# A routed two-layer network after a Fourier transform: where TensorE turns the tokens, and the pass order of layer 2

## The chip, the cores and the metric

The kernel runs on one core of a Trainium2 chip. The metric is the device time of one launch in microseconds (us). TensorE's granted clock has two levels here, 1.2 and 2.4 GHz; 1.00 in a view of stretches is 2.4.

## The reference

```
X = real(fft(fft(x, axis=1), axis=2)); x: (8, 3072, 256), then seen as (24576, 256)
layer 1: logits = cosine of x with 8 expert embeddings / tau
layer 2: logits = x @ w_gate
both:    e = argmax(logits);  g = softmax(logits)[e]
         out = g * (relu(x @ w1[e]) @ w2[e]);  w1: 256 -> 1024, w2: 1024 -> 256
```

## The kernel before

One program does everything in four stages: the transform with the routing of layer 1 (to about 480 us), the experts of layer 1 with the routing of layer 2 beside them, a table of tiles, and the experts of layer 2. The change lies in the two expert stages, which the loop `for m in range(2)` writes with the same code (m = 0 is layer 1, tensors named m0_..., m = 1 is layer 2).

**Tiles.** Routing has sorted the tokens by expert into records in device memory. A tile is 256 tokens of one expert; each layer has 103. They are worked in groups of four (j = 0 to 3): a first group, a loop on every engine that runs 24 times, and a last group of three tiles.

**Precision.** Every fp32 product is done in three passes of TensorE: high with high (4-byte operands in the type fp32r, lines 1157 and 1200), and two 2-byte passes, low with high and high with low (lines 1164 and 1166 for the up-projection, 1207 and 1209 for the down-projection). All have 256 moving columns and a 128x128 stationary operand. `top_half` reads the upper two bytes of a 4-byte value as bf16.

**One tile on TensorE.** The up-projection fills four PSUM banks of 512 columns, with 12 passes each. The down-projection has 48 passes into one bank. Both are written in two orders, by layer: in layer 1 a bank has its four 4-byte passes and then eight 2-byte passes that alternate (the down-projection 16, then 32); in layer 2 every two 4-byte passes are followed by their four 2-byte ones. `body` runs, for tile j of a group: up(j+1), in layer 1 five small matmuls for the ranks of the routing (line 1231 on, 8 columns each), turn_x(j+2), down(j). turn_x is four transposes of 128x128 fp32 blocks of the token tile into the PSUM bank xbank (line 1136).

**The other engines.** They are in order, and semaphores join them.
- ScalarE: rounds each up bank with relu (line 1084), then, after the four banks, copies xbank to xT_high (line 1078), and scales the down-projection's result (line 1115).
- VectorE: makes the low halves of the hidden values, bank by bank (line 967), after the fourth bank the low half xT_low of the turned tokens (line 956), and in layer 1 also 16 dot products a tile for the next gate (line 979, four behind each bank), the router's small steps (lines 1003 to 1035) and once in a group a split of weights (line 1059).
- SyncE issues the loads of tokens and weights; GpSimd scatters the results.

**What sets the order.** The code of each engine is written out by hand. up(j) waits for xT_ready of tile j, which line 956 gives, and for hT_ready of the bank that it overwrites.

Of the kernel before, what the change touches and what calls it, by code (L numbers as in the profile page):

```python
# [6 lines left out]
P = 128  # L7
# [43 lines left out]
def transform_and_experts(nc, x, emb, tau, weights, w_gate, fmat, rowmat, fullmat, tokens, ident_in, tri_in,  # L51
# [141 lines left out]
    with ctx:  # L193
# [581 lines left out]
        for m in range(2):  # L775
            with ExitStack() as sm:
# [4 lines left out]
                xT_high = sb(name + "xT_high", [P, 2, TILE], f32r, sm)  # L781
                xT_low = sb(name + "xT_low", [P, 2, TILE], bf16, sm)
# [165 lines left out]
                def _(dve):  # L948
# [3 lines left out]
                    def low_x(g, j):  # L952
# [3 lines left out]
                        nc.vector.tensor_tensor(xT_low[:], xbank[:].rearrange("p (c t) -> p c t", c=2), xT_high[:].bitcast(f32),  # L956
# [118 lines left out]
                def _(act):  # L1075
                    def turn_x(t):
                        act.wait_ge(x_turned, t + 1)
                        nc.scalar.activation(xT_high[:].rearrange("p c t -> p (c t)"), xbank[:], ACT.Copy).then_inc(xT_high_done, 1)  # L1078

                    def relu(g, j):  # L1080

                        for i in range(4):
# [10 lines left out]
                    turn_x(0)  # L1093
                    relu(0, 0)
                    turn_x(1)
# [28 lines left out]
                def _(pe):  # L1124
# [4 lines left out]
                    def turn_x(g, j):  # L1129

                        pe.wait_ge(x_in[j % 4], (g + j // 4) * 16 + 16)
                        if not (isinstance(g, int) and g == 0 and j == 0):
                            pe.wait_ge(xT_ready, g * 4 + j)
                        for c in range(2):
                            for s in range(2):
                                last = nc.tensor.transpose(xbank[:, c * TILE + s * P:c * TILE + (s + 1) * P],  # L1136
                                                           xt[:, j % 4, s, c * P:(c + 1) * P], ident[:])
                        last.then_inc(x_turned, 1)

                    def up(g, j, banks):  # L1140
# [9 lines left out]
                        for i in banks:  # L1150
# [3 lines left out]
                            def big(f, c):  # L1154
                                at = c * FF + f * P
                                h = hbank[i][:, (f % 2) * TILE:(f % 2 + 1) * TILE]
                                nc.tensor.matmul(h, up_high[:, j % 2, at:at + P], xT_high[:, c, :],  # L1157
                                                 start=(c == 0 and f % 2 == 0), stop=False, skip_group_check=True)

                            def small(f, c, part):  # L1160
                                at = c * FF + f * P
                                h = hbank[i][:, (f % 2) * TILE:(f % 2 + 1) * TILE]
                                if part == 0:
                                    return nc.tensor.matmul(h, top_half(up_high[:, j % 2, at:at + P]), xT_low[:, c, :],  # L1164
                                                            start=False, stop=False, skip_group_check=True)
                                return nc.tensor.matmul(h, up_low[:, j % 2, at:at + P], top_half(xT_high[:, c, :]),  # L1166
# [170 lines left out]
```

## Time and profile before

| | |
|---|---|
| median of 3 runs | 3011.88 us (3009.49 to 3012.14) |
| profiled execution | 3010.11 us, of which the span 3008.3 us |
| busy: TensorE, weight loads, VectorE, ScalarE, GpSimd | 91%, 80%, 63%, 35%, 21% |
| mean granted clock of TensorE | 0.96 of 2.4 GHz |

The page lists busy time for each engine: PE is TensorE's matmuls, PEld its weight loads (which run beside matmuls), DVE VectorE, ACT ScalarE. A matmul's row starts when it is issued, so the time that one pass costs is read from start to start, not from its length, which holds a latency of the pipeline too. In the timeline, neighbouring instructions of one line are one row (x4), with the length of all four.

### The profile page before, as it was taken

Reading aid. Unit: us, or ns where it says so; the run is one execution under the profiler, and the core shown is the slowest. Engines: PE = TensorE matmul, PEld = TensorE weight load, DVE = VectorE, ACT = ScalarE, POOL = GpSimd, SP = SyncE. Lnnn points to the kernel's source line nnn. Section 1 sums busy time; section 2 is a strip of 40 time slices with the busy share of each in tenths; the row PEclk is TensorE's granted clock in tenths of the full one; section 3 lists DMA queues with packets and bytes.
Section 4 is the critical chain, followed back from the end, with each engine's and each line's share of the span. In section 5 each row is a group of like instructions: output and inputs, shape, how many; then the busy total and the mean of one; then the engine's idle time right before and its main releaser. Section 6 shows DMA issues by size and latency. Waiting matters only on the chain. (4 is left out here: it accounts for less than half of the span.)

```text
span 3008.3 us, 81536 instructions
## 1 busy us (share of the span) xinstructions
PE 2726.5 (91%) x22933; PEld 2411.4 (80%) x22934; DVE 1894.7 (63%) x7285; ACT 1038.5 (35%) x2269; POOL 643.9 (21%) x620
## 2 busy tenths in 40 slices
PE   5666662999999999999999959999999999999998
PEld 4665662888888888888888848888888888888886
DVE  8898873789898989989898962332323232322322
ACT  3545442333333333333333313333333332333332
POOL 0455454011111111111111111111111111111111
PEclk9888885999999999999999979999999999999999
DMA  8576455333424242423232251222211311221210
GB/s 277 169 231 216 164 170 176 111 112 115 134 86 153 72 153 65 136 88 111 91 116 88 67 196 44 89 73 94 89 62 49 102 49 42 89 84 44 89 42 21
DMA packets 194629, 327.71 MB, mean 109 GB/s; under 512 B 21652, under 2 KB 137633, under 8 KB 188066
## 3 DMA queue, kind: packets, MB, share of 16 engines
q1 hardware_dynamic: 165474, 250.25, 26.1%
q0 software_dynamic: 28992, 75.94, 7.1%
q14 instruction: 141, 1.16, 0.1%
q8 instruction: 22, 0.36, 0.1%
HBM read 779.66 MB, written 135.23 MB: 304 GB/s over the span
## 5 line engine op out<-in xcount | busy, mean ns | idle before, releaser
L967 DVE SCALAR_TENSOR_TENSOR m_hT_low<-m_hbank,m_hT_high 128x512 bf16<-128x512 f32 x824 | 567.3, 689 | 959.0 <-ACT m_hT_high L1084 950.0
L1157 PE MATMUL m_hbank<-m_xT_high,up_high 128*128 128x256 f32 x3296 | 696.7, 313 | 29.1 <-DVE m_xT_low L956 26.5
L1164 PE MATMUL m_hbank<-m_xT_low,up_high 128*128 128x256 bf16 x3296 | 718.7, 277 | 0.0
L1084 ACT ACTIVATE m_hT_high<-m_hbank 128x512 fp32r<-128x512 f32 x824 | 492.5, 598 | 649.5 <-PE m_hbank L1166 649.5
L1166 PE MATMUL m_hbank<-m_xT_high,up_low 128*128 128x256 bf16 x3296 | 713.0, 276 | 0.0
L1207 PE MATMUL m_ybank<-ring_high,m_hT_low 128*128 x3296 | 703.9, 279 | 0.0
L1209 PE MATMUL m_ybank<-ring_low,m_hT_high 128*128 x3296 | 684.9, 270 | 0.0
L1200 PE MATMUL m_ybank<-ring_high,m_hT_high 128*128 x3296 | 618.9, 305 | 1.2 <-issue 1.2
L979 DVE SCALAR_TENSOR_TENSOR m_product<-m_yr,m_gates 128x256 f32<-128x256 f32 x1648 | 598.0, 418 | 0.2 <-ACT m_yr L1115 0.2
L1157 PEld LDWEIGHTS m_hbank<-m_xT_high,up_high 128*128 128x128 f32 x3296 | 471.8, 189 | 68.7 <-DVE m_hT_low L967 26.5
L1115 ACT ACTIVATE m_yr<-m_ybank,m_meta 128x256 f32<-128x256 f32 x412 | 173.2, 471 | 988.7 <-PE m_ybank L1209 988.7
L1200 PEld LDWEIGHTS m_ybank<-ring_high,m_hT_high 128*128 128x128 f32 x3296 | 449.8, 189 | 10.4 <-issue 1.6
L940 POOL DMA_INDIRECT records<-m_yr,m_idx x206 | 216.1, 1049 | 1049.4 <-DVE m_first L1015 914.4
L940 POOL DMA_INDIRECT out<-m_yr,m_idx x206 | 200.9, 975 | 1027.2 <-ACT m_yr L1115 993.9
L1209 PEld LDWEIGHTS m_ybank<-ring_low,m_hT_high 128*128 128x128 bf16 x3296 | 317.7, 96 | 47.8
L1166 PEld LDWEIGHTS m_hbank<-m_xT_high,up_low 128*128 128x128 bf16 x3296 | 322.0, 98 | 41.2
L1164 PEld LDWEIGHTS m_hbank<-m_xT_low,up_high 128*128 128x128 bf16 x3296 | 255.4, 98 | 69.4
L1207 PEld LDWEIGHTS m_ybank<-ring_high,m_hT_low 128*128 128x128 bf16 x3296 | 252.3, 97 | 70.5
L406 POOL DMA_INDIRECT records<-yrec,dest x192 | 225.5, 1175 | 277.6 <-issue 143.0
L635 PE MATMUL vbank<-fm,arena 128*128 128x256 f32 x352 | 123.1, 436 | 75.4 <-DVE arena L492 75.4
L1136 PE MATMUL m_xbank<-ident,m_xt 128*128 128x128 f32 x824 | 127.9, 278 | 65.8 <-DMA m_xt<-records 65.8
L956 DVE TENSOR_TENSOR m_xT_low<-m_xbank,m_xT_high 128x512 bf16<-128x512 f32 x206 | 140.0, 680 | 43.9 <-ACT m_xT_high L1078 43.9
(186 smaller groups left out, 2196.3 us busy)
## 6 DMA issues: line engine op xcount, KB each, us to landing
ring_high<-w_high SPq DMA_DIRECT2D x212, 1024.0 KB, 8.8
up_high<-w_high SPq DMA_DIRECT2D x208, 1024.0 KB, 6.8
ring_low<-w_low SPq DMA_DIRECT2D x212, 512.0 KB, 10.2
up_low<-w_low SPq DMA_DIRECT2D x208, 512.0 KB, 8.3
m_xt<-records SPq DMA_DIRECT2D x208, 258.0 KB, 3.0
m_raw<-in_weights SPq DMA_DIRECT2D x24, 698.0 KB, 6.0
w_high<-m_high SPq DMA_DIRECT2D x24, 698.0 KB, 4.6
raw<-in_weights SPq DMA_DIRECT2D x64, 256.0 KB, 4.5
```

What stands on the lines that cost most here:

```text
L406: pool.indirect_dma_start(records[0], bass.IndirectOffsetOnAxis(dest[:, s:s + 1], 0), yrec[:, s, :], None, bounds_check=ROWS - 1, oob_is_e ...
L940: pool.indirect_dma_start(target, bass.IndirectOffsetOnAxis(idx[:, j, s:s + 1], 0), yr[:, j, s, 0:width], None, bounds_check=bound, oob_is ...
L967: nc.vector.scalar_tensor_tensor(hT_low[:, j % 2, 2 * i:2 * i + 2, :], hbank[i][:].rearrange("p (c t) -> p c t", c=2), 0.0, hT_high[:, j % ...
L979: nc.vector.scalar_tensor_tensor(product[:, n % 4, :], yr[:, j % 4, s, 0:DIM], 1.0, gates[:, e, :], ALU.mult, ALU.mult, accum_out=logits2[ ...
L1084: nc.scalar.activation(hT_high[:, j % 2, 2 * i:2 * i + 2, :], hbank[i][:].rearrange("p (c t) -> p c t", c=2), ACT.Relu).then_inc(hT_high_d ...
L1115: y = nc.scalar.activation(yr[:, j, s, 0:DIM], ybank[:, s * DIM:(s + 1) * DIM], ACT.Copy, scale=meta[:, j, s, 0:1])
L1157: nc.tensor.matmul(h, up_high[:, j % 2, at:at + P], xT_high[:, c, :], start=(c == 0 and f % 2 == 0), stop=False, skip_group_check=True)
L1164: return nc.tensor.matmul(h, top_half(up_high[:, j % 2, at:at + P]), xT_low[:, c, :], start=False, stop=False, skip_group_check=True)
L1166: return nc.tensor.matmul(h, up_low[:, j % 2, at:at + P], top_half(xT_high[:, c, :]), start=False, stop=(c == 1), skip_group_check=True)
L1200: nc.tensor.matmul(y, hT_high[:, j % 2, c, s * P:(s + 1) * P], ring_high[:, bass.ds(slot + c * DIM, DIM)], start=(c == 0 and s == 0), stop ...
L1207: return nc.tensor.matmul(y, hT_low[:, j % 2, c, s * P:(s + 1) * P], top_half(ring_high[:, cols]), start=False, stop=False, skip_group_che ...
L1209: return nc.tensor.matmul(y, top_half(hT_high[:, j % 2, c, s * P:(s + 1) * P]), ring_low[:, cols], start=False, stop=(c == FC - 1), skip_g ...
```

## The change

1. **Transposes.** The four transposes of tile j+2 no longer stand in a block ahead of down(j). They stand singly in the first bank of up(j+1): its eight 2-byte passes are four pairs, and one transpose stands between the two passes of each pair. The wait for the tokens' load stands ahead of the first pair.
2. **Two buffers.** xT_high and xT_low have two buffers, used in turn by tiles. ScalarE copies xbank to xT_high after the second bank's relu, not after the fourth. VectorE's order of work is as it was.
3. **Order of passes.** Layer 2 has, in both projections, the order that layer 1 had: all 4-byte passes of a bank (or of the down-projection), then the 2-byte passes in alternation. Layer 1 keeps its order of passes.

The diff, cut:

```
-                xT_high = sb(name + "xT_high", [P, 2, TILE], f32r, sm)
-                xT_low = sb(name + "xT_low", [P, 2, TILE], bf16, sm)
+                xT_high = sb(name + "xT_high", [P, 2, 2, TILE], f32r, sm)
+                xT_low = sb(name + "xT_low", [P, 2, 2, TILE], bf16, sm)
...
 ScalarE:
-                                relu(g, j + 1)
+                                relu(g, j + 1, range(2))
+                            if not (last and j >= 1):
+                                turn_x(g, j + 2)
+                            if not (last and j == 2):
+                                relu(g, j + 1, range(2, 4))
                             if m == 0 and not (first and j < 2):
                                 exp(g * 4 + (j - 2))
-                            if not (last and j >= 1):
-                                turn_x(g * 4 + (j + 2))
...
 TensorE:
+                    def turn_block(j, n):
+                        c, s = n // 2, n % 2
+                        return nc.tensor.transpose(xbank[:, c * TILE + s * P:c * TILE + (s + 1) * P],
+                                                   xt[:, j % 4, s, c * P:(c + 1) * P], ident[:])
...
+                            for f, c, h, at in pieces:
+                                nc.tensor.matmul(h, up_high[:, j % 2, at:at + P], xT_high[:, j % 2, c, :], start=(f == 2 * i and c == 0),
+                                                 stop=False, skip_group_check=True)
+                            if turns and i == 0:
+                                pe.wait_ge(x_in[(j + 1) % 4], (g + (j + 1) // 4) * 16 + 16)
+                            for n, (f, c, h, at) in enumerate(pieces):
+                                nc.tensor.matmul(h, top_half(up_high[:, j % 2, at:at + P]), xT_low[:, j % 2, c, :], start=False,
+                                                 stop=False, skip_group_check=True)
+                                if turns and i == 0:
+                                    turned = turn_block(j + 1, n)
+                                last = nc.tensor.matmul(h, up_low[:, j % 2, at:at + P], top_half(xT_high[:, j % 2, c, :]), start=False,
+                                                        stop=(c == 1), skip_group_check=True)
+                            if turns and i == 0:
+                                turned.then_inc(x_turned, 1)
                             last.then_inc(h_ready, 1)
...
-                        if m == 0:
-                            for s in range(2):
-                                for c in range(FC):
-                                    big(s, c)
...
-                        else:
-                            for c in range(FC):
-                                for s in range(2):
-                                    big(s, c)
-                                for part in range(2):
-                                    for s in range(2):
-                                        last = small(s, c, part)
+                        for s, c, y, rows, cols in pieces:
+                            nc.tensor.matmul(y, hT_high[:, j % 2, c, rows], ring_high[:, cols], start=(s == 0 and c == 0), stop=False,
+                                             skip_group_check=True)
+                        for s, c, y, rows, cols in pieces:
+                            nc.tensor.matmul(y, hT_low[:, j % 2, c, rows], top_half(ring_high[:, cols]), start=False, stop=False,
+                                             skip_group_check=True)
+                            last = nc.tensor.matmul(y, top_half(hT_high[:, j % 2, c, rows]), ring_low[:, cols], start=False,
+                                                    stop=(c == FC - 1), skip_group_check=True)
...
-                                up(g, j + 1, range(4))
+                                up(g, j + 1, range(4), not (last and j >= 1))
                             if m == 0 and not (first and j < 2):
                                 ranks(g, j - 2)
-                            if not (last and j >= 1):
-                                turn_x(g, j + 2)
                             down(g, j, slots[j])
```

In the rows of order below, the changed kernel's lines are 1155 (4-byte pass of up), 1161 and 1165 (its 2-byte passes), 1134 (transposes), 1187 (4-byte pass of down); ISA rows are address steps of the engine's own.

TensorE before, layer 1, first tile of the first group: the end of the fourth bank of up, and what follows.

```order
L1157 MATMUL m_hbank<-m_xT_high,up_high 128x256 [waits m0_hT_ready]
L1157 MATMUL m_hbank<-m_xT_high,up_high 128x256 x3
L1164 MATMUL m_hbank<-m_xT_low,up_high 128x256
L1166 MATMUL m_hbank<-m_xT_high,up_low 128x256
...
L1136 MATMUL m_xbank<-ident,m_xt 128x128 [waits m0_xT_ready,m0_x_in2]
L1136 MATMUL m_xbank<-ident,m_xt 128x128 x3
L1200 ISA [waits m0_hT_ready,w_first0_0]
L1200 MATMUL m_ybank<-ring_high,m_hT_high 128x256
```

TensorE now, the first bank of the same up.

```order
L1155 MATMUL m_hbank<-m_xT_high,up_high 128x256 [waits m0_hT_ready,m0_up_in1,m0_xT_ready]
L1155 MATMUL m_hbank<-m_xT_high,up_high 128x256 x3
L1161 MATMUL m_hbank<-m_xT_low,up_high 128x256 [waits m0_x_in2]
L1134 MATMUL m_xbank<-ident,m_xt 128x128
L1165 MATMUL m_hbank<-m_xT_high,up_low 128x256
L1161 MATMUL m_hbank<-m_xT_low,up_high 128x256
L1134 MATMUL m_xbank<-ident,m_xt 128x128
L1165 MATMUL m_hbank<-m_xT_high,up_low 128x256
```

The four transposes have moved from behind the fourth bank into the first, each with a 2-byte pass on either side, and the wait for the tokens (x_in) with them.

TensorE before, layer 2, one bank of up.

```order
L1157 MATMUL m_hbank<-m_xT_high,up_high 128x256 [waits m1_hT_ready]
L1157 MATMUL m_hbank<-m_xT_high,up_high 128x256
L1164 MATMUL m_hbank<-m_xT_low,up_high 128x256 x2
L1166 MATMUL m_hbank<-m_xT_high,up_low 128x256 x2
L1157 MATMUL m_hbank<-m_xT_high,up_high 128x256 x2
L1164 MATMUL m_hbank<-m_xT_low,up_high 128x256 x2
L1166 MATMUL m_hbank<-m_xT_high,up_low 128x256 x2
```

TensorE now, layer 2, the second bank of up.

```order
L1155 MATMUL m_hbank<-m_xT_high,up_high 128x256 [waits m1_hT_ready]
L1155 MATMUL m_hbank<-m_xT_high,up_high 128x256 x3
L1161 MATMUL m_hbank<-m_xT_low,up_high 128x256
L1165 MATMUL m_hbank<-m_xT_high,up_low 128x256
L1161 MATMUL m_hbank<-m_xT_low,up_high 128x256
L1165 MATMUL m_hbank<-m_xT_high,up_low 128x256
```

Each bank goes from 4-byte to 2-byte passes once, not twice.

ScalarE before, in the loop of layer 1, one tile.

```order
L1084 ACTIVATE m_hT_high<-m_hbank 128x512 [waits m0_h_ready]
L1083 REGISTER_ALU
L1084 ACTIVATE m_hT_high<-m_hbank 128x512 [waits m0_h_ready]
L1083 REGISTER_ALU
L1084 ACTIVATE m_hT_high<-m_hbank 128x512 [waits m0_h_ready]
L1083 REGISTER_ALU
L1084 ACTIVATE m_hT_high<-m_hbank 128x512 [waits m0_h_ready]
L1088 ISA
L1089 ACTIVATE m_exp<-m_shift 128x16 [waits m0_route]
L1077 REGISTER_ALU
L1078 ACTIVATE m_xT_high<-m_xbank 128x512 [waits m0_x_turned]
```

ScalarE now, the same.

```order
L1084 ACTIVATE m_hT_high<-m_hbank 128x512 [waits m0_h_ready]
L1083 REGISTER_ALU
L1084 ACTIVATE m_hT_high<-m_hbank 128x512 [waits m0_h_ready]
L1077 ISA
L1078 ACTIVATE m_xT_high<-m_xbank 128x512 [waits m0_x_turned]
L1083 REGISTER_ALU
L1084 ACTIVATE m_hT_high<-m_hbank 128x512 [waits m0_h_ready]
L1083 REGISTER_ALU
L1084 ACTIVATE m_hT_high<-m_hbank 128x512 [waits m0_h_ready]
L1088 ISA
L1089 ACTIVATE m_exp<-m_shift 128x16 [waits m0_route]
```

The copy of the turned tokens (line 1078) has moved from behind four relus and the router's exp to between the second and third relu.

## Rows read from the trace of the kernel before

**Rows 1.** Stretches of layers 1 and 2: busy PE, PEld, DVE, ACT, POOL; clock, DMA, GB/s.

```profile
1000.00:1500.00 500.00, 489.73 (x4383) 436.28 (x4380) 450.12 (x2293) 172.19 (x345) 86.20 (x83) 1.00 0.32 106
...
1900.00:2400.00 500.00, 499.72 (x4290) 437.46 (x4289) 150.01 (x298) 159.91 (x301) 83.86 (x86) 1.00 0.25 82
```

**Rows 2.** The waits view of TensorE over the whole span: total, times, longest.

```profile
PE m_hbank L1157 <- DVE m_xT_low L956: 26.5, 28, 1.6
```

**Rows 3.** The timeline of VectorE in layer 1: start, length, instruction, [idle before].

```profile
1201.25 0.18 DVE L1019 TENSOR_TENSOR m_onehot<-desc,m_first 128x16 bf16<-128x16 f32 x1
...
1205.58 0.69 DVE L967 SCALAR_TENSOR_TENSOR m_hT_low<-m_hbank,m_hT_high 128x512 bf16<-128x512 f32 x1 [4.15 <-ACT m_hT_high L1084]
...
1226.83 0.69 DVE L967 SCALAR_TENSOR_TENSOR m_hT_low<-m_hbank,m_hT_high 128x512 bf16<-128x512 f32 x1 [0.23 <-ACT m_hT_high L1084]
...
1260.10 0.68 DVE L956 TENSOR_TENSOR m_xT_low<-m_xbank,m_xT_high 128x512 bf16<-128x512 f32 x1
```

**Rows 4.** The timeline of ScalarE in layer 1.

```profile
1201.78 0.60 ACT L1084 ACTIVATE m_hT_high<-m_hbank 128x512 fp32r<-128x512 f32 x1 [0.87 <-PE m_hbank L1166]
...
1226.20 0.60 ACT L1084 ACTIVATE m_hT_high<-m_hbank 128x512 fp32r<-128x512 f32 x1 [0.54 <-PE m_hbank L1166]
```

**Rows 5.** The timeline of TensorE in layer 1.

```profile
1224.54 0.71 PE L1157 MATMUL m_hbank<-m_xT_high,up_high 128*128 128x256 f32 x4
...
1230.15 0.17 PE L1231 MATMUL m_rbank<-m_onehot,tri_bf 128*128 128x8 bf16 x1
...
1230.28 0.64 PE L1136 MATMUL m_xbank<-ident,m_xt 128*128 128x128 f32 x4
...
1230.67 2.14 PE L1200 MATMUL m_ybank<-ring_high,m_hT_high 128*128 x16
...
1232.65 0.29 PE L1207 MATMUL m_ybank<-ring_high,m_hT_low 128*128 x1
...
1236.15 0.36 PE L1157 MATMUL m_hbank<-m_xT_high,up_high 128*128 128x256 f32 x1
...
1260.90 0.73 PE L1157 MATMUL m_hbank<-m_xT_high,up_high 128*128 128x256 f32 x4 [0.98 <-DVE m_xT_low L956]
```

**Rows 6.** The timeline of TensorE in layer 2, one tile.

```profile
2416.51 0.48 PE L1157 MATMUL m_hbank<-m_xT_high,up_high 128*128 128x256 f32 x2
...
2422.15 0.60 PE L1136 MATMUL m_xbank<-ident,m_xt 128*128 128x128 f32 x4
...
2422.51 0.37 PE L1200 MATMUL m_ybank<-ring_high,m_hT_high 128*128 x1
...
2428.11 0.36 PE L1157 MATMUL m_hbank<-m_xT_high,up_high 128*128 128x256 f32 x1
```

**Rows 7.** The same in layer 2, with the weight loads (PEld).

```profile
2410.45 0.47 PEld L1136 LDWEIGHTS m_xbank<-ident,m_xt 128*128 128x128 f32 x4
...
2410.56 0.60 PE L1136 MATMUL m_xbank<-ident,m_xt 128*128 128x128 f32 x4
...
2410.92 0.48 PE L1200 MATMUL m_ybank<-ring_high,m_hT_high 128*128 x2
...
2411.24 0.11 PEld L1207 LDWEIGHTS m_ybank<-ring_high,m_hT_low 128*128 128x128 bf16 x2
...
2411.24 0.40 PE L1207 MATMUL m_ybank<-ring_high,m_hT_low 128*128 x2
```

**Rows 8.** The timeline of TensorE at a late tile of layer 1 without transposes.

```profile
1743.99 0.17 PE L1231 MATMUL m_rbank<-m_onehot,tri_bf 128*128 128x8 bf16 x1
...
1746.10 0.29 PE L1207 MATMUL m_ybank<-ring_high,m_hT_low 128*128 x1
```

**Rows 9.** The view of one line: length in ns, least, median and most.

```profile
L1136 PEld LDWEIGHTS m_xbank<-ident,m_xt x824: 137/140/230, 518.5 to 2970.4; 128*128 128x128 f32 x165
...
L1136 PE MATMUL m_xbank<-ident,m_xt x824: 270/272/477, 518.5 to 2970.6; 128*128 128x128 f32 x165
...
L641 PE MATMUL vbank<-fm,arena x64: 272/275/275, 39.3 to 449.7; 128*128 128x128 f32 x64
```

More of the change, by code:

```diff
@@ L1075, in _, with turn_x, relu @@
                 def _(act):
[L1076 to L1082, printed above, removed]
+                    def turn_x(g, j):
+                        act.wait_ge(x_turned, g * 4 + (j + 1))
+                        nc.scalar.activation(xT_high[:, j % 2, :, :].rearrange("p c t -> p (c t)"), xbank[:], ACT.Copy).then_inc(xT_high_done, 1)
+                    def relu(g, j, banks):
+                        for i in banks:
                             act.wait_ge(h_ready, g * 16 + (4 * j + i + 1))
@@ L1092, in _ @@
                         act.sem_inc(split_stored, 32)
-                    turn_x(0)
-                    relu(0, 0)
-                    turn_x(1)
+                    turn_x(0, 0)
+                    relu(0, 0, range(2))
+                    turn_x(0, 1)
+                    relu(0, 0, range(2, 4))
                     def body(g, first, last):
@@ L1127, in slot_of, with up @@
                                              min_val=0, max_val=(RING - 1) * W2)
[L1129 to L1134, printed above, removed]
-                            for s in range(2):
[L1136 to L1140, printed above, removed]
+                    def turn_block(j, n):
+                        c, s = n // 2, n % 2
+                        return nc.tensor.transpose(xbank[:, c * TILE + s * P:c * TILE + (s + 1) * P],
+                                                   xt[:, j % 4, s, c * P:(c + 1) * P], ident[:])
+                    def up(g, j, banks, turns):
                         begins = isinstance(g, int) and g == 0
@@ L1153, in up @@
                                 pe.wait_ge(hT_ready, g * 16 + (j * 4 + i - 3))
[L1154 to L1166, printed above, removed]
-                                                        start=False, stop=(c == 1), skip_group_check=True)
@@ L1211, in down @@
-                        if m == 0:
-                            for s in range(2):
-                                for c in range(FC):
-                                    big(s, c)
-                            for s in range(2):
-                                for c in range(FC):
-                                    small(s, c, 0)
-                                    last = small(s, c, 1)
-                        else:
-                            for c in range(FC):
-                                for s in range(2):
-                                    big(s, c)
-                                for part in range(2):
-                                    for s in range(2):
-                                        last = small(s, c, part)
+                        t3 = j - 3
@@ new lines, in down @@
+                        if isinstance(g, int) and g == 0 and t3 <= 0:
+                            pe.wait_ge(w_first[m][j], 32)
+                        else:
+                            pe.wait_ge(w_in[t3 % 4], (g + t3 // 4) * 32 + 32 * (t3 % 4 != 0))
+                        if not (isinstance(g, int) and g == 0 and j == 0):
+                            pe.wait_ge(y_scaled, g * 4 + j)
+                        pe.wait_ge(hT_ready, g * 16 + (4 * j + 4))
+                        pieces = [(s, c, ybank[:, s * DIM:(s + 1) * DIM], slice(s * P, (s + 1) * P), bass.ds(slot + c * DIM, DIM))
+                                  for s in range(2) for c in range(FC)]
```

46 lines of the change are left out of this document (8 added, 38 removed).

## Prediction

> **What bounds the kernel now.** I read the stretches first. In layer 2 TensorE is busy 499.72 of 500 us with VectorE at 150, all at a granted clock of 1.00; in layer 1 TensorE is busy 489.73 us and VectorE 450.12 [rows 1]. Layer 2 is TensorE's alone: every nanosecond of a tile counts 103 times. Layer 1 needs a second look, since both engines are nearly full. The waits view gives TensorE's: 26.5 us in 28 waits for xT_low, VectorE's line 956, at the head of an up-projection [rows 2]. About one falls in each of the loop's 24 groups.
>
> The timelines of one group show why. VectorE ends a group's last small step at 1201.43 and starts its next low half at 1205.58, an idle of 4.15 us put down to ScalarE [rows 3]; but ScalarE's relu had begun at 1201.78 and ended at 1202.38 [rows 4]. So some 3.2 us of it are VectorE's own way back to the loop's head. After that it runs behind. It catches up once: at 1226.83 it waits 0.23 us, and there ScalarE's relu of a first bank (begun 1226.20, ended 1226.80) really is what it waits for [rows 3, 4]. From 1226.83 it runs in its own order, one return to the loop's head included, to the end of line 956 at 1260.78 (1260.10 and 0.68), and TensorE, idle for 0.98 us, starts up at 1260.90 [rows 3, 5]. Hence a loop through both engines: TensorE's start of up at 1224.54, 2.29 us to VectorE's release, 34.07 us of VectorE to TensorE's start at 1260.90, then one tile of TensorE (11.6) to the same place of the next group: 47.96 us a group. What lengthens the 2.29 or that one tile lengthens each of 24 groups; what shortens the other three tiles there is lost in the wait.
>
> **Part 1, the pass order of layer 2.** A tile of layer 2 takes 5.64 us from the head of up to its transposes (2416.51 to 2422.15) and 5.60 us for down (2422.51 to 2428.11) [rows 6]. Layer 1, in the order that layer 2 is to have, takes 5.61 us for the same up passes (1224.54 to 1230.15) and 5.48 us for down (1230.67 to 1236.15) [rows 5]. That is 0.15 us a tile, or 0.15 x 103 = 15.5 us saved; nothing hides it, since nothing else is late there: VectorE has 70% idle. The order has 16 changes from 4-byte to 2-byte passes a tile now and 5 then, so a change costs 0.15 / 11 = 0.0136 us. Rows 7 show what it is: the 2-byte weight load behind 4-byte passes starts at 2411.24, with its own matmul, where the transposes' load starts at 2410.45, 0.11 ahead of theirs at 2410.56 [rows 7]. A 2-byte load waits for a 4-byte pass to end.
>
> **Part 2, what four transposes cost.** Four in a block have a row of 0.60 us with the last one's 0.27 in it, so (0.60 - 0.27) / 3 = 0.11 us each, 0.44 a tile in layer 2 [rows 7, 9]. Between 2-byte passes I need the bound of those 0.11: the load or the streaming. A transpose's row is 272 ns, an 8-column matmul's 170 [rows 5, 9]; the 0.10 between them is streaming. The plain fp32 matmul of 128 columns in the transform, whose operands are as wide, has 275 [rows 9]. So I take the streaming as the bound: a transpose keeps its 0.11 and hides no more than now. It is 4-byte work, though, and a 2-byte load now follows each: four changes more, 4 x 0.0136 = 0.05. The four cost D = 0.49 us. The price of a 2-byte load behind a transpose is in no row; below, the ends are D = 0.22 (each transpose half of a 256-column pass of 0.11) and, above, D = 0.65 (0.04 more each for its own load, which is what the first costs behind the ranks: 0.64 instead of 0.60 for four [rows 5, 7]). I take 0.49, next to 0.44.
>
> Layer 2: 103 x (0.49 - 0.44) = 5.2 us added.
>
> **Part 3, layer 1.** Here the block stood behind the ranks. From the first rank matmul to the first 2-byte pass of down is 2.50 us with it (1230.15 to 1232.65) and 2.11 us in a late tile that has none (1743.99 to 1746.10) [rows 5, 8]. Taking it out saves only 0.39, as the 4-byte load of down then stands uncovered behind the short rank matmuls. A tile grows by 0.49 - 0.39 = 0.10. More weighs that the first bank, on which VectorE's release hangs, ends D = 0.49 later. Both lie on the loop: 0.59 a group, x 24 = 14.2 us; TensorE's wait grows from 0.98 to about 1.2.
>
> Do the earlier copy and the two buffers give it back? ScalarE's copy no longer precedes line 956 closely, but VectorE reaches 956 right behind the fourth bank's low half, late by its own work, and its order is untouched. No gain. ScalarE's copy (0.6) fits between relus that come every 1.38 us. The wait for tokens now stands four banks earlier with all of the bank's pairs behind it; the tokens are loaded over two tiles ahead, so nothing. SyncE's next token load waits for VectorE's meta copy as before.
>
> **Sum.** -15.5 + 5.2 + 14.2 = +3.9 us, on the profiled execution's 3010.1 us: 3014.0. That execution is 1.8 us under the median of the runs, 3011.9, so timed it is 3015.8. As a formula the change is 151 D - 70.1: it crosses zero at D = 0.464, -6 at 0.425 and +6 at 0.504. 6 us is 0.2%, about what a measurement here can tell.
>
> **Rivals.**
> - A, the transposes are bound by their loads. Then between 2-byte passes, which cover a load, each costs half of 0.11 plus the change, D = 0.27: 151 x 0.27 - 70.1 = -29, 2983 us. For it: the transposes' load is the longer kind, 140 ns [rows 9]. Against: 272 against 170 ns. The Trainium skill has this rule (TensorE: Matmul & The Clock Gate, LDWEIGHTS (loading the stationary operand)): a load takes 128 / 1.2 = 107 ns for 128 columns, and by its matmul gap a 128-column pass needs only 56. By these the block's 0.11 would be all load; the streaming in the rows speaks against it.
> - B, a 2-byte load behind a transpose is free, D = 0.44: -3.7, 3008 us. For it: no row has this pair, and a transpose is no arithmetic pass. The same page of the Trainium skill (the part on the 16 sub-arrays) says that TensorE's queue pulls weight loads ahead of matmuls in flight. Rows 7 disagree behind a 4-byte pass; behind a transpose no row shows it.
> - C, the other side, slower: each transpose breaks the stream on both sides, D = 0.65: +28, 3040 us. Its place is the first bank; it decides from D = 0.504, that is 0.016 us more for each transpose than I take. For it: 0.04 uncovered behind the ranks. Against: behind 256-column passes the load has 0.11 to hide in and does.
> - E, the loop through VectorE does not lengthen, because its return to the loop's head absorbs a later release. Layer 1 then adds next to nothing: -15.5 + 5.2 = -10.3, 3002 us. For it: it is idle there for 4.15 us. Against: the return follows its last step, so it moves with it; and the once-a-group 0.03 us between relu and VectorE.
> - F, the order of layer 2 gives nothing because address steps of down are written for each pass: +3.9 + 12 = +16. Against: layer 1 has the same steps and is the faster.
>
> **Chances.** The forecast 0.52, B 0.17, C 0.12, A 0.06, E 0.09, F 0.04. Predicted time 3015.8. The range runs from E's 3002 to past half the way to C, 3028. Faster by over 0.2% (under 3005.9): A, E less a few us of error, a tail of B: 0.15. Slower (over 3017.9): C, F and the forecast's upper third, 0.30. Within 0.2%: 0.55.
>
> **What would show it.** Layer 2's tile from 11.60 to 11.50, of which down falls to 5.48; up rises to about 5.61 + 0.49 = 6.10. In the first bank, about 0.12 from a transpose to the pass behind it, against 0.11. A group of layer 1 goes from 47.96 to 48.5, its one wait for xT_low longer, not gone, and VectorE's release 0.49 later behind the head of up. If a transpose takes 0.06 there, A holds; if the group stays at 48.0, E; if layer 2's tile is longer than 11.6, C.

## The result and the profile after

In 20 runs of each, side by side, the changed kernel takes 3007.57 us in the median and the kernel before 3012.1 us: ratio 0.9985, 95% interval 0.9979 to 0.9991. It is 4.5 us faster, clear of noise and on the other side of zero from the 3.9 us more that were forecast, though inside the range. The profiled execution took 3008.12 us, its span 3006.3 us.

The stretches view first, the same columns and stretches as before [rows 1].

```profile
1000.00:1500.00 500.00, 488.61 (x4356) 436.36 (x4355) 450.26 (x2298) 170.29 (x340) 85.53 (x83) 1.00 0.31 101
1900.00:2400.00 500.00, 498.73 (x4344) 447.64 (x4343) 151.31 (x304) 160.87 (x303) 83.64 (x86) 1.00 0.25 82
```

TensorE did 54 more matmuls in the stretch of layer 2 (4290 to 4344) and 27 fewer in that of layer 1 (4383 to 4356): layer 2 gained and layer 1 lost. The waits view, whole span, answers to [rows 2]:

```profile
PE m_hbank L1155 <- DVE m_xT_low L956: 30.9, 27, 2.0
```

TensorE's wait for xT_low has grown from 26.5 us, not gone. Cutting the span at the end of a tile's scaled results (line 1115 before, 1118 now) gives the balance in us:

| stretch | before | after | difference |
|---|---|---|---|
| up to the first transpose of layer 1 | 518.5 | 521.0 | +2.5 |
| beginning of layer 1 (first transpose to first result) | 25.7 | 26.9 | +1.2 |
| layer 1, first result to last | 1213.5 | 1221.95 | +8.45 |
| between the layers | 28.2 | 27.9 | -0.3 |
| beginning of layer 2 | 25.4 | 26.8 | +1.4 |
| layer 2, first result to last | 1184.1 | 1168.8 | -15.3 |
| the end | 12.9 | 12.9 | 0 |

The first line is code that nothing touched and differs from execution to execution (516.4 to 521.0 in the traces here); without it the lines sum to -4.5, the difference of the medians.

One tile of layer 2 in the timeline of TensorE, to set against [rows 6 and 7], with the weight loads at the first transposes:

```profile
2410.55 0.73 PE L1155 MATMUL m_hbank<-m_xT_high,up_high 128*128 128x256 f32 x4
2411.12 0.28 PE L1161 MATMUL m_hbank<-m_xT_low,up_high 128*128 128x256 bf16 x1
2411.24 0.27 PE L1134 MATMUL m_xbank<-ident,m_xt 128*128 128x128 f32 x1
2411.36 0.28 PE L1165 MATMUL m_hbank<-m_xT_high,up_low 128*128 128x256 bf16 x1
2411.47 0.27 PE L1161 MATMUL m_hbank<-m_xT_low,up_high 128*128 128x256 bf16 x1
...
2416.53 0.36 PE L1187 MATMUL m_ybank<-ring_high,m_hT_high 128*128 x1
...
2421.99 0.36 PE L1155 MATMUL m_hbank<-m_xT_high,up_high 128*128 128x256 f32 x1
```

```profile
2411.12 0.10 PEld L1161 LDWEIGHTS m_hbank<-m_xT_low,up_high 128*128 128x128 bf16 x1
2411.14 0.14 PEld L1134 LDWEIGHTS m_xbank<-ident,m_xt 128*128 128x128 f32 x1
2411.25 0.10 PEld L1165 LDWEIGHTS m_hbank<-m_xT_high,up_low 128*128 128x128 bf16 x1
```

Up takes 5.98 us (6.10 was forecast) and down 5.46. The 2-byte load behind a transpose starts at 2411.25, 0.11 ahead of its matmul at 2411.36: it is pulled ahead. The load behind the 4-byte passes starts at 2411.12 with its own matmul, as before. That is the pair for which no row stood before, and it went the other way than I took it.

Layer 1, VectorE and TensorE, against [rows 3 and 5]:

```profile
1209.99 0.17 DVE L1019 TENSOR_TENSOR m_onehot<-desc,m_first 128x16 bf16<-128x16 f32 x1
1214.11 0.69 DVE L967 SCALAR_TENSOR_TENSOR m_hT_low<-m_hbank,m_hT_high 128x512 bf16<-128x512 f32 x1 [3.94 <-ACT m_hT_high L1084]
...
1220.66 0.68 DVE L956 TENSOR_TENSOR m_xT_low<-m_xbank,m_xT_high 128x512 bf16<-128x512 f32 x1
...
1235.86 0.69 DVE L967 SCALAR_TENSOR_TENSOR m_hT_low<-m_hbank,m_hT_high 128x512 bf16<-128x512 f32 x1 [0.73 <-ACT m_hT_high L1084]
```

```profile
1221.47 0.73 PE L1155 MATMUL m_hbank<-m_xT_high,up_high 128*128 128x256 f32 x4 [1.02 <-DVE m_xT_low L956]
...
1233.13 0.72 PE L1155 MATMUL m_hbank<-m_xT_high,up_high 128*128 128x256 f32 x4
...
1269.70 0.73 PE L1155 MATMUL m_hbank<-m_xT_high,up_high 128*128 128x256 f32 x4 [1.00 <-DVE m_xT_low L956]
```

The loop through both engines is there as told: from TensorE's head of up at 1233.13 VectorE's release comes 2.73 us later (2.29 before, so D = 0.44), its idle there is 0.73 instead of 0.23, and from the release to TensorE's start at 1269.70 are 33.84 us (34.07 before). The group is 1269.70 - 1221.47 = 48.23 us.

### The profile page after: what moved, and what is told of

Read it like the earlier page. It is cut to its first block and busy times, and to the rows that moved or that the text cites. A ratio compares the mean times of both kernels' runs of the same rounds, so it can differ in the third digit from the quotient of the medians.

```text
span 3006.3 us, 81332 instructions
## 1 busy us (share of the span) xinstructions
PE 2717.5 (90%) x22933; PEld 2432.6 (81%) x22934; DVE 1894.4 (63%) x7285; ACT 1038.1 (35%) x2269; POOL 641.7 (21%) x620
## 5 line engine op out<-in xcount | busy, mean ns | idle before, releaser
L1161 PE MATMUL m_hbank<-m_xT_low,up_high 128*128 128x256 bf16 x3296 | 816.7, 275 | 0.0
L1165 PE MATMUL m_hbank<-m_xT_high,up_low 128*128 128x256 bf16 x3296 | 813.5, 277 | 0.0
L1192 PE MATMUL m_ybank<-ring_low,m_hT_high 128*128 x3296 | 742.8, 270 | 0.0
L1155 PE MATMUL m_hbank<-m_xT_high,up_high 128*128 128x256 f32 x3296 | 596.7, 303 | 36.2 <-DVE m_xT_low L956 30.9
L1187 PE MATMUL m_ybank<-ring_high,m_hT_high 128*128 x3296 | 441.8, 287 | 1.2 <-issue 1.1
L1187 PEld LDWEIGHTS m_ybank<-ring_high,m_hT_high 128*128 128x128 f32 x3296 | 404.0, 188 | 2.9 <-issue 1.5
L1161 PEld LDWEIGHTS m_hbank<-m_xT_low,up_high 128*128 128x128 bf16 x3296 | 320.7, 97 | 68.6
L1190 PEld LDWEIGHTS m_ybank<-ring_high,m_hT_low 128*128 128x128 bf16 x3296 | 315.0, 96 | 62.7
L1134 PE MATMUL m_xbank<-ident,m_xt 128*128 128x128 f32 x824 | 226.1, 276 | 65.4 <-DMA m_xt<-records 65.4
L1134 PEld LDWEIGHTS m_xbank<-ident,m_xt 128*128 128x128 f32 x824 | 117.0, 142 | 76.9 <-DMA m_xt<-records 65.6
```

What stands on the lines that cost most here:

```text
L1134: return nc.tensor.transpose(xbank[:, c * TILE + s * P:c * TILE + (s + 1) * P], xt[:, j % 4, s, c * P:(c + 1) * P], ident[:])
L1165: last = nc.tensor.matmul(h, up_low[:, j % 2, at:at + P], top_half(xT_high[:, j % 2, c, :]), start=False, stop=(c == 1), skip_group_check= ...
L1187: nc.tensor.matmul(y, hT_high[:, j % 2, c, rows], ring_high[:, cols], start=(s == 0 and c == 0), stop=False, skip_group_check=True)
L1190: nc.tensor.matmul(y, hT_low[:, j % 2, c, rows], top_half(ring_high[:, cols]), start=False, stop=False, skip_group_check=True)
L1192: last = nc.tensor.matmul(y, top_half(hT_high[:, j % 2, c, rows]), ring_low[:, cols], start=False, stop=(c == FC - 1), skip_group_check=True)
```

## The experiments

In the table a group is four tiles of the loop in us, the mean of 21 groups of the profiled execution. Ratios are to the kernel before, run beside each on the same chip.

| kernel | median us (before beside it) | ratio, 95% | group layer 1 | group layer 2 |
|---|---|---|---|---|
| before | | | 47.91 | 46.66 |
| changed | 3007.57 (3012.1) | 0.9985 (0.9979 to 0.9991) | 48.29 | 46.06 |
| order only | 2995.88 (3008.69) | 0.9957 (0.9943 to 0.9970) | 47.83 | 46.18 |
| turns only | 3021.64 (3008.69) | 1.0041 (1.0028 to 1.0055) | 48.34 | 46.62 |
| turns in second bank | 2995.6 (3008.69) | 0.9962 (0.9948 to 0.9975) | 47.88 | 46.12 |
| low half early | 3000.26 (3008.69) | 0.9974 (0.9964 to 0.9984) | 48.39 | 46.06 |
| second bank, low half early | 3005.47 (3009.26) | 0.9989 (0.9980 to 0.9998) | 48.28 | 46.12 |
| the same, stores earlier | 2989.17 (3009.26) | 0.9939 (0.9925 to 0.9952) | 47.70 | 46.12 |
| the same, raw load later | 2989.65 (3009.39) | 0.9935 (0.9922 to 0.9949) | 47.73 | 46.13 |
| plain fp32 matmuls | 3081.5 (3009.26) | 1.0239 (1.0225 to 1.0253) | 49.32 | 47.88 |
| second bank, beginning mended | 2995.11 (3009.26) | 0.9960 (0.9947 to 0.9974) | 47.86 | 46.12 |
| fp32r passes of 128 columns | 2992.55 (3009.39) | 0.9946 (0.9931 to 0.9961) | 48.33 | 45.56 |
| block in first bank | 3009.14 (3009.39) | 0.9998 (0.9989 to 1.0007) | 48.32 | 46.15 |

**The two parts apart.** Order only: the kernel before, with

```
-                            if m == 0:
+                            if True:
                                 for f in pair:
                                     for c in range(2):
                                         big(f, c)
```

and the same in down.

> The kernel before, with layer 2 alone in layer 1's order of passes; the transposes stay a block ahead of down. Theory: the order is worth what the two layers' rows differ by, 0.14 to 0.15 us a tile, so layer 2's tile goes from 11.60 to 11.45 and the time falls by 15 us (ratio 0.995); layer 1's group stays at 47.9. Rival: the 0.18 us that a tile of layer 2 lost in the changed kernel came in good part from the scattered transposes; then this one gains under 9 us.

Measured: 13 us less (ratio 0.9957). Layer 2 from first result to last fell by 12.4 us, 0.12 a tile on the mean and not 0.15: three tiles of a group gain 0.14, the one with the loop's branch only 0.06. Layer 1 stayed (47.83 against 47.91 a group). One tile, head of up to head of up, is 11.44 (11.60 in [rows 6]):

```profile
2408.40 0.36 PE L1157 MATMUL m_hbank<-m_xT_high,up_high 128*128 128x256 f32 x1
...
2419.84 0.36 PE L1157 MATMUL m_hbank<-m_xT_high,up_high 128*128 128x256 f32 x1
```

Turns only is the changed kernel, whose layer 2 has the old order of passes again, a transpose between the two passes of each 2-byte pair of its first bank:

```
+                                for c in range(2):
+                                    both = [x for x in pieces if x[1] == c]
+                                    for x in both:
+                                        p4(*x)
...
+                                    for part, p in enumerate((pa, pb)):
+                                        p(*both[0])
+                                        if turns and i == 0:
+                                            turned = turn_block(j + 1, 2 * c + part)
+                                        last = p(*both[1])
```

> The changed kernel with layer 2 back in its old order of passes: single transposes and two buffers alone. Theory: a transpose costs the same 0.11 us between 2-byte passes as in a block, so layer 2's tile stays at 11.60; layer 1's group grows by the first bank's delay of 0.44 us less some return of VectorE, to 48.3, 9 us in all; and both layers begin with 1 us more. Slower by 8 to 12 us (ratio 1.003 to 1.004). Rival (as in the prediction): a 2-byte load behind a transpose pays 0.0136 us, tile of layer 2 at 11.65, slower by 17 us. Rival: the scattering itself gains, tile under 11.57.

Measured: 13.0 us more (ratio 1.0041). The group of layer 2 is 46.62 against 46.66: the scattered transposes neither cost nor give there by themselves. Layer 1, first result to last, took 9.7 us more. So the order brings the gain of the change, and the transposes only cost, all of it in layer 1 and the layers' beginnings. The two ratios together make 0.9998, the change has 0.9985; about 1.9 us of layer 2 belong to the two together (15.3 - 12.4 - 1.0); what makes them is not shown.

**Where layer 1's loss hangs.** The changed kernel with `if turns and i == 1:` in place of `i == 0`, in three places.

> The changed kernel with its four single transposes in the second bank of up instead of the first. Theory: layer 1's group grew because VectorE's one release a group hangs on the end of the first bank. The second bank's end, 0.44 us later, is still ahead of VectorE, which needs 1.98 us a bank against TensorE's 1.38. So the group falls from 48.3 to 47.95 and the time to 12 to 13 us under the kernel before (ratio 0.996). Rival: the group grew because the single transposes slow VectorE or ScalarE wherever they stand; then it stays at 48.3 and the time at 4 us under.

Measured: the group is back at 47.88 and VectorE's idle at the release at 0.28, as before the change:

```profile
1033.25 0.69 DVE L967 SCALAR_TENSOR_TENSOR m_hT_low<-m_hbank,m_hT_high 128x512 bf16<-128x512 f32 x1 [0.28 <-ACT m_hT_high L1084]
```

The time is 11 to 13 us under before. The same four transposes cost nothing one bank later: the place was the cost, through the first bank's end. Nor do they gain anything there: the ratio, 0.9962, is that of the order alone, 0.9957, within the intervals.

**The wait itself.** The changed kernel with VectorE's line 956 behind the third bank:

```
-                                if i == 3 and not (last and j >= 1):
+                                if i == 2 and not (last and j >= 1):
                                     low_x(g, j + 2)
```

In the beginning of each layer line 956 for the second tile also goes ahead of the last bank's low half, here and in the three kernels that follow from this one.

> The changed kernel, VectorE's low half of the turned tokens behind the third bank's low half instead of the fourth, in the layers' beginning as well. Theory: TensorE's wait of 1.0 us a group hangs on it alone and goes; a group then takes what VectorE needs without waiting, about 47.5 us (TensorE needs 47.1), 18 us less than the changed kernel, and the beginnings lose their gap of 2.3 us: 22 to 27 us under the kernel before (ratio 0.992). Rival: VectorE is the bound and TensorE's wait moves to hT_ready of a bank; then the group stays near 48.2.

Measured: 8 us less than before, not 22 to 27. (The profiled execution, 3004.74 us, is the longest of this kernel's nine.) Some groups did take 46.9 us, but two took 53.0 and 53.7, and from the fourteenth on most 47.9 to 48.5. VectorE's return to the loop's head, 3.9 to 4.2 us in the steady part of the kernels above, took 3.9 to 7.4. One of the two longest, and TensorE's wait behind it:

```profile
969.51 0.17 DVE L1019 TENSOR_TENSOR m_onehot<-desc,m_first 128x16 bf16<-128x16 f32 x1
976.56 0.69 DVE L967 SCALAR_TENSOR_TENSOR m_hT_low<-m_hbank,m_hT_high 128x512 bf16<-128x512 f32 x1 [6.87 <-issue]
```

```profile
981.94 0.58 PE L1156 MATMUL m_hbank<-m_xT_high,up_high 128*128 128x256 f32 x1 [3.13 <-DVE m_xT_low L956]
```

My theory named the loop rightly and its length wrongly. I took the return as fixed, and it is not. The next three kernels ask why. The first has both edits:

```
-                            if turns and i == 0:
+                            if turns and i == 1:
...
-                                if i == 3 and not (last and j >= 1):
+                                if i == 2 and not (last and j >= 1):
```

> The changed kernel with the transposes in the second bank and VectorE's low half of the tokens behind the third bank's, both edits that were run singly. Theory: with TensorE's wait gone VectorE never idles but at its return to the loop's head, and that return now falls beside SyncE's burst of transfers at the group's end, so it takes 4.5 to 7 us instead of 3.9; the group stays at 48.0 to 48.4 on the mean and the ratio at 0.996 to 0.998, no better than the second bank alone. Rival: the early low half lost time only through the transposes in the first bank; then the group is 47.2 and the ratio 0.990.

Measured: ratio 0.9989, group 48.28, returns of 4.7 to 5.5 us in most of the later groups. The place of the transposes did not matter any more: in the later groups VectorE was the bound, and TensorE waited 1.1 to 1.8 us for it in most of them. The second moves the stores of the split weights:

```
-                        if splits:
+                            if splits and j == 2:
                                 sp.wait_ge(low_done, g + 1)
                                 sp.dma_start(flat_high[:, bass.ds(at + LAYER, SPLIT)], high[:].bitcast(f32)).then_inc(split_stored, 16)
                                 sp.dma_start(flat_low[:, bass.ds(at + LAYER, SPLIT)], low[:]).then_inc(split_stored, 16)
```

> As the one before, and SyncE issues the two stores of split weights (1 MB a group together) behind the third tile of a group instead of the fourth, away from VectorE's return to the loop's head. Theory: the return is a fetch of instructions that shares the DMA engines with those stores; it falls back to 4 us or less, VectorE's group is 47.1 to 47.4 and the ratio 0.988 to 0.990. Rival: the return does not depend on the transfers; then nothing changes against the one before.

Measured: 20 us under before, the fastest of all with the next one, though the ratio of 0.9939 stays short of the 0.988 to 0.990 expected. The returns are 3.9 to 4.2 us again in all but two of the groups. The stretches view over single returns (after the span: PE, PEld, DVE, ACT, POOL busy, clock, share of the 16 DMA engines, GB/s) shows what differs, here for the kernel before:

```profile
1201.50:1205.50 4.00, 4.00 (x37) 3.57 (x35) 0.00 (x0) 1.79 (x3) 1.61 (x2) 1.00 0.50 186
```

for the one with the early low half alone:

```profile
969.70:976.50 6.80, 6.80 (x64) 6.19 (x63) 0.00 (x0) 2.39 (x5) 1.67 (x2) 1.00 0.93 290
1646.30:1650.80 4.50, 4.50 (x45) 4.13 (x43) 0.01 (x1) 2.39 (x5) 1.68 (x2) 1.00 0.81 286
```

and for this one:

```profile
1628.80:1632.70 3.90, 3.90 (x40) 3.56 (x38) 0.01 (x1) 2.21 (x5) 1.68 (x2) 1.00 0.67 207
```

The DMA engines are busy 0.93 and 0.81 in the long returns, 0.50 and 0.67 in the short ones, and in the return the view of queues has two packets of the queue named instruction:

```profile
q14 instruction: 2, 0.02, 0.9%
```

(in the long one, 969.7 to 976.5). When they come makes the difference. In the kernel before they lie in the first 2.3 us of the return (1201.5 to 1203.8):

```profile
q14 instruction: 2, 0.02, 3.1%
```

and in the long return there is none up to 973.5; both lie in its last 3 us (973.5 to 976.5):

```profile
q14 instruction: 2, 0.02, 2.0%
```

So VectorE waits at the loop's head for two transfers that start late when the DMA engines are full. That they bring its own instructions is what their queue's name and their place say; the trace does not show whose they are. Over all returns of the loop but those of its first groups, in the kernel before and in the four with the early low half in the loop, every one of 4.4 us or more has the DMA engines at least 0.79 busy, and every one of 4.2 us or less at most 0.75. The two returns that stay long (7.3 and 6.4 us) have SyncE load an expert's down-weights, 1.5 MB, just ahead. The third puts the load of raw weights off as well:

```
-                            sp.wait_ge(low_done, g)
-                            sp.dma_start(raw[:], flat_w[:, bass.ds(at + LAYER, SPLIT)]).then_inc(raw_in, 16)
...
                                 load_x(sp, g * 4 + (j + 4), j)
+                            if splits and j == 0:
+                                sp.wait_ge(low_done, g)
+                                sp.dma_start(raw[:], flat_w[:, bass.ds(at + LAYER, SPLIT)]).then_inc(raw_in, 16)
```

> The kernel with the transposes in the second bank, the early low half and the earlier stores, and SyncE issues the load of raw weights (0.7 MB a group) behind the first tile's token load, after VectorE's return to the loop's head. Theory: the return shares the DMA engines with what SyncE issues just before it, so it stays at 3.9 us in all groups but those in which an expert's down-weights (1.5 MB) are really loaded there; groups 47.1 to 47.5, time 0 to 6 us under the one with earlier stores alone (ratio 0.992 to 0.994). Rival: 3.9 us is the fetch's own length with free engines; then nothing changes.

Measured: nothing changes. In most returns the share of the DMA engines fell from about 0.7 to between 0.4 and 0.55, and the returns stayed at 3.9 to 4.2 us; the two with down-weights stayed at 7.1 and 6.8. So 3.9 us is the floor of the return here, and only a burst right at it makes it longer. For the stores this is shown by moving them; for the down-weights it is read from their place alone.

**What holds back a 2-byte load.** First the changed kernel with plain matmuls by the identity:

```
-                        return nc.tensor.transpose(xbank[...], xt[:, j % 4, s, c * P:(c + 1) * P], ident[:])
+                        return nc.tensor.matmul(xbank[...], xt[:, j % 4, s, c * P:(c + 1) * P], ident[:], start=True, stop=True)
```

> The changed kernel with plain fp32 matmuls by the identity instead of the four transposes (same operands, same places). Theory: a 2-byte weight load behind a 4-byte pass that does arithmetic waits for its end (0.013 us, as behind the 4-byte passes of up and down), behind a transpose it does not; so a tile of layer 2 goes from 11.42 to 11.47 or more and the time up by 5 us or more. Rival: what spares the transposes is their short moving side of 128 columns or the plain fp32 type; then the tile stays at 11.42.

Measured: 72 us more, and neither was right. The view of the line shows why:

```profile
L1134 PE MATMUL m_xbank<-ident,m_xt x1648: 273/275/582, 518.9 to 3038.8; 128*128 128x128 f32 x184
```

There are 1648 of them, not 824: each plain fp32 matmul is recorded as two passes of 0.11 us. A tile of layer 2 grew by 0.46 us, 4 x 0.11, which leaves next to nothing for a held-back load; the 2-byte pass behind such a pair starts 0.112 after it, and its load is pulled ahead:

```profile
2307.14 0.31 PEld L1134 LDWEIGHTS m_xbank<-ident,m_xt 128*128 128x128 f32 x2
2307.37 0.10 PEld L1165 LDWEIGHTS m_hbank<-m_xT_high,up_low 128*128 128x128 bf16 x1
```

```profile
2307.48 0.28 PE L1165 MATMUL m_hbank<-m_xT_high,up_low 128*128 128x256 bf16 x1
```

So arithmetic is not what does it. Then, in layer 2 alone, passes of the type fp32r with 128 columns stand where the transposes stood, so that this kernel leaves layer 2's tokens unturned:

```
+                                    turned = nc.tensor.matmul(xbank[:, tc * TILE + ts * P:tc * TILE + (ts + 1) * P], up_high[:, j % 2, at:at + P],
+                                                              xT_high[:, j % 2, c, 0:P], start=True, stop=True)
```

> The changed kernel, and in layer 2 the four transposes are 128-column passes of the type fp32r (weights and turned tokens of the same tile), so layer 2's tokens are not turned and its output is left wrong. Theory: the 0.013 us belongs to the type fp32r, whose pass holds back a 2-byte weight load; then each costs 0.067 us (128 columns at half of a 256-column pass's 0.108, and 0.013), unless its own load of 0.11 is the bound, and the load behind it starts with its own matmul and not 0.11 ahead. Rival: it belongs to the length of 256 columns; then the 2-byte load behind starts at once. From start to start I look at the pass behind: 0.12 by the theory, 0.108 by the rival, beside whatever the short pass itself takes.

Measured, the loads and the matmuls of the first bank (1165 is the new pass, 1169 the 2-byte pass behind it):

```profile
2401.26 0.19 PEld L1165 LDWEIGHTS m_xbank<-m_xT_high,up_high 128*128 128x128 f32 x1
2401.43 0.10 PEld L1169 LDWEIGHTS m_hbank<-m_xT_high,up_low 128*128 128x128 bf16 x1
```

```profile
2401.28 0.31 PE L1165 MATMUL m_xbank<-m_xT_high,up_high 128*128 128x128 f32 x1
2401.43 0.29 PE L1169 MATMUL m_hbank<-m_xT_high,up_low 128*128 128x256 bf16 x1
2401.56 0.27 PE L1161 MATMUL m_hbank<-m_xT_low,up_high 128*128 128x256 bf16 x1
```

The load of 1169 starts with its own matmul, at 2401.43, and the next pass comes 0.126 us after that matmul (0.114 behind a transpose, 0.115 behind a plain fp32 pair, in the mean of layer 2's loop). It is the type: an fp32r pass holds the 2-byte load behind it back, at 128 columns as at 256; a transpose or a plain fp32 pass does not. The length of the 4-byte load (0.19 us) is not the reason: a plain fp32 pass's load has 0.19 too, and the 2-byte load behind it starts 0.11 later. The four together took 0.30 us of a tile where the transposes take 0.43 (the tile went from 11.42 to 11.29): 0.075 each, less 0.012 for the held-back load, so my estimate is that 128 fp32r columns stream in a little over half the 0.108 of a transpose.

**Singly or in a block.** The changed kernel with

```
-                                if turns and i == 0:
-                                    turned = turn_block(j + 1, n)
+                                if turns and i == 0 and n == 0:
+                                    for k in range(4):
+                                        turned = turn_block(j + 1, k)
```

> The changed kernel with its four transposes as one block in the first bank, between the two passes of the first 2-byte pair, not singly. Theory: where a transpose stands between passes costs nothing, so the four take 0.44 us as they did ahead of down; layer 2's tile is 11.42 to 11.44, layer 1's group 48.3, the time within 3 us of the changed kernel (ratio 0.9975 to 0.9995 against before). Rival: standing singly is what took 0.03 us off a tile of layer 2 beyond the order; then the tile is 11.45 and the time 3 to 6 us over the changed kernel.

Measured: the rival, by a little. A group of layer 2 is 46.15 against 46.06 (2.5 us in the layer), the ratio 0.9998 against 0.9985, with intervals that touch. The transposes themselves have the same 0.109 either way. Over a tile, start to start, up took 13 ns more and down 20. Of the 13, 8 lie in the 4-byte passes of up, and of the 20, 15 in the 2-byte passes of down; the edit touches neither. Where it comes from is open.

**The beginnings.** The kernel with the second bank, and VectorE's first tile of each layer with line 956 ahead of the last bank's low half:

```
-                    low_hidden(0, 0, range(4))
-                    low_x(0, 1)
+                    low_hidden(0, 0, range(3))
+                    low_x(0, 1)
+                    low_hidden(0, 0, range(3, 4))
```

> The changed kernel with the transposes in the second bank, and VectorE's low half of the second tile's tokens before the last bank's low half in the beginning of each layer alone. Theory: the 2.3 us gap of TensorE at the head of the second up and the stretch at half clock behind it (3.4 us in the granted clock) cost each layer's beginning 1.3 us more than before; without them each beginning is 23.5 to 24.5 us from first transpose to first scaled tile instead of 26.1, 4 to 5 us less than with the second bank alone, ratio 0.9945. Rival: the half clock there comes of the load of weights and stays; then 1 us less in each.

Measured: 24.9 and 24.65 us from first transpose to first result, 26.1 and 26.2 without the edit, so 1.3 and 1.5 less, under what was expected. The time does not tell the two kernels apart (0.9960 and 0.9962). In neither of the two is there a second stretch at half clock in the beginnings, so what was gained is about the wait itself: at the head of the second up it fell from 2.01 to 0.63 us. The changed kernel does have such a stretch in both beginnings, 3.4 us each, as turns only and the block in the first bank have. In layer 1 it comes behind a wait of 2.01 us at 533.74; the granted clock is the third value from the end:

```profile
534.60:537.90 3.30, 3.30 (x17) 2.77 (x16) 0.00 (x0) 0.60 (x1) 0.00 (x0) 0.50 1.02 420
```

against the same place in the kernel before, behind a wait of 1.58 us:

```profile
531.60:534.90 3.30, 3.29 (x28) 3.00 (x28) 0.03 (x1) 0.82 (x2) 0.00 (x0) 1.00 1.02 425
```

17 matmuls in 3.3 us instead of 28. With the transposes in the second bank the wait is 2.0 us too but the clock stays up, so the wait alone does not decide it. That kernel's beginnings are 0.8 and 0.6 us shorter than the changed kernel's; the other 0.5 and 0.8 us over the kernel before are there without a second such stretch.

## Why the prediction was wrong

The step that failed is in part 2: "It is 4-byte work, though, and a 2-byte load now follows each: four changes more, 4 x 0.0136 = 0.05. The four cost D = 0.49 us." Measured, D is 0.44, at the release in layer 1 (2.73 - 2.29), and 0.43 to 0.44 in the first bank of both layers. I had read 0.0136 us off the change from 4-byte to 2-byte passes and given it to all 4-byte work; it belongs to the type fp32r. By the prediction's own formula, 151 D - 70.1, D = 0.44 gives -3.7 us, its rival B, and the measurement is -4.5; that the two lie so close is in part luck, as the balance below shows. Rival B's reason holds as well: behind a transpose the load is pulled ahead, as the page of the Trainium skill (TensorE: Matmul & The Clock Gate, the part on the 16 sub-arrays) says it. Behind an fp32r pass a 2-byte load is not.

One more slip in the working: rival C was said to decide from 0.016 us a transpose more than I take. That is counted from 0.11; from the 0.1225 that I took (D = 0.49) it is 0.0035.

Point by point:
- Part 1, the order. Direction and cause right; 12.4 us measured alone against 15.5, since three tiles of a group gained 0.14 us and the one with the loop's branch 0.06, not 0.15.
- Part 2, a transpose is bound by its streaming: right, 0.109 between 2-byte passes and 0.108 in a block, and rival A is out (128-column fp32r passes, with loads no shorter, cost 0.075). The charge behind it: wrong, 5.2 us forecast. Layer 2 lost none of that and gained 1.0 us (turns only) to 2.9 us (on top of the order).
- Part 3, layer 1. Mechanism right, and shown by the second bank. Size: 0.59 a group forecast, 0.35 to 0.39 measured. With D = 0.44, and the 0.04 by which a tile of layer 1 grew, the steps give 0.44 + 0.04 = 0.48; VectorE's return to the loop's head, 4.05 us in the mean of the groups before and 3.96 after, gives back 0.09. In all 8.45 us against 14.2. TensorE's wait grew to 1.02, not 1.2.
- The two buffers and the earlier copy bring nothing in VectorE's old order: right. What they allow, line 956 earlier, was worth something only with the stores moved.
- Not foreseen: 2.6 us more in the two beginnings, 1.4 of it gone with the transposes in the second bank, where the second stretch at half clock is missing.

The balance from +3.9 to -4.5: the charge behind transposes -7.6 (151 x 0.05: 5.2 in layer 2, 2.4 in layer 1), the order's size +3.1 (12.4 for 15.5), what layer 2 gained beyond the order -2.9, the rest of layer 1's size -3.3, the beginnings +2.6, between the layers -0.3; together -8.4. The charge alone decided the sign: without it the forecast would have been B's -3.7. The other misses nearly cancel.

## What to carry to other kernels

Where two engines take turns being late, find the one instruction a period at which the late engine really waits (its idle ends right behind its releaser), and put nothing ahead of it; the same work a bank later was free. Measure a change's parts singly: here the order alone (ratio 0.9957) gave more than the whole change (0.9985). Read a cost for each kind of instruction from rows of that kind: a price seen behind fp32r passes did not hold behind transposes of the same width. And when a wait is removed, ask what the freed engine now runs into: here its way back to the loop's head met a burst of transfers.

## What the runs showed of the hardware that I had not expected

- A 2-byte weight load is not pulled ahead of an fp32r pass in flight (0.012 us each), but it is ahead of a transpose or a plain fp32 pass (0.11 us ahead).
- A plain fp32 matmul is recorded as two passes of 0.11 us for 128 columns (1648 records for 824 instructions), where an fp32r one and a transpose are one.
- VectorE's return to the head of a loop of four tiles takes 3.9 us at the least in the steady part, and 4.4 to 7.4 us where the DMA engines are 0.8 to 0.9 busy. In the return two packets of the queue named instruction are moved, and in the two longest of the kernel with the early low half alone the first starts about 4 us in, where 1 us is usual.
- 4-byte transposes of 128 columns stream in 0.108 us, as long as 256 columns of a 2-byte pass (0.108 to 0.115), and by the estimate above about 1.7 times as long as 128 columns of fp32r.
